# Attention scores from three products over 64 rows, with a head's keys split over both row halves

## What was changed

From the third pair on, a unit's scores are made of q_hi k_hi, q_hi k_lo and q_lo k_hi as three products over 64 rows for each half of the keys. One half of the keys is read from the parts on the rows of the head, the other half from copies on the other 64 rows, and the products go to the two in turn. The parts have two buffers instead of one, five transfers instead of nine make the copies, GpSimd makes the two rests in one instruction instead of two and waits for the scores of the pair before last instead of for the stacking transfers, and the last query tile is loaded with 128 columns instead of 64 (those behind the 64 tokens are not used).

```diff
@@ tiles
-            parts = tile("parts", [P, 4, S], F32R)
-            stacked_qk = [[tile(f"qk{n}{h}", [P, 3, S], F32R) for h in range(2)] for n in range(2)]
+            parts = [tile(f"parts{n}", [P, 4 * S], F32R) for n in range(2)]
+            crossed = [tile(f"crossed{n}", [P, 2 * S + 2 * NC], F32R) for n in range(2)]
...
+            spacer = tile("spacer", [P, S + TAIL])
...
+        def slot(par, n):
+            return parts[par][:, n * S:(n + 1) * S]
...
         def prepared_by(pair):
 
-            return 0 if pair < 1 else 3 + 6 * (pair - 1)
+            return 0 if pair < 1 else 3 + 5 * (pair - 1)
@@ transfers
-            def stack(pair):
+            def cross(pair):
                 par = pair % 2
                 at_least(sp, scores_ready, UNITS * (pair - 1) if pair >= NATIVE + 2 else 0)
                 sp.wait_ge(prepared, prepared_by(pair))
-                main, tail = slice(0, FULL * P), slice(FULL * P, S)
-                for h in range(2):
-                    src = parts[h * D:(h + 1) * D, :, :].bitcast(F32)
-                    for n in range(2):
-                        dst = stacked_qk[par][h][n * D:(n + 1) * D, :, :].bitcast(F32)
-                        if h == 0 and n == 0:
-                            moves = [(dst, src[:, 0:3, :])]
-                        else:
-                            moves = [(dst[:, 0, :], src[:, 3 * n, :])]
-                            if h == 0:
-                                moves += [(dst[:, 1:3, :], src[:, 1:3, :])]
-                            else:
-
-                                moves += [(dst[:, 1:3, TAIL:S], src[:, 1:3, main]), (dst[:, 1:3, 0:TAIL], src[:, 1:3, tail])]
-                        for to, part in moves:
-                            sp.dma_start(to, part).then_inc(stacked[par], 16)
+                low, high = slice(0, D), slice(D, P)
+                src = parts[par][:, :].bitcast(F32).rearrange("p (a n s) -> p a n s", a=2, n=2)
+                q, k = src[:, :, 0, :], src[:, :, 1, :]
+                to_q = crossed[par][:, 0:2 * S].bitcast(F32).rearrange("p (a s) -> p a s", a=2)
+                to_k = crossed[par][:, 2 * S:].bitcast(F32).rearrange("p (a s) -> p a s", a=2)
+
+                moves = [(to_q[high], q[low]), (to_k[high], k[low, :, NC:]), (to_q[low], q[high]),
+                         (to_k[low, :, 0:TAIL], k[high, :, FULL * P:]), (to_k[low, :, TAIL:], k[high, :, 0:NC - TAIL])]
+                for to, part in moves:
+                    sp.dma_start(to, part).then_inc(crossed_over[par], 16)
@@ GpSimd
                 pool.wait_ge(prepared, before + 3)
-                at_least(pool, stacked[1 - par], stacks(pair - 1))
-                pool.tensor_tensor(parts[:, 0:2, :], by_cos[:, :, :], zeros[:, :, :], ALU.add).then_inc(prepared, 1)
+                at_least(pool, scores_ready, UNITS * (pair - 1) if pair >= NATIVE + 2 else 0)
+                hi, lo = (parts[par][:, n * S:(n + 2) * S].rearrange("p (n s) -> p n s", n=2) for n in (0, 2))
+                pool.tensor_tensor(hi, by_cos[:, :, :], zeros[:, :, :], ALU.add).then_inc(prepared, 1)
                 pool.wait_ge(prepared, before + 4)
-                for n in range(2):
-                    pool.tensor_tensor(parts[:, 3 - n, :], by_cos[:, n, :], parts[:, n, :].bitcast(F32),
-                                       ALU.subtract).then_inc(prepared, 1)
+                pool.tensor_tensor(lo, by_cos[:, :, :], hi.bitcast(F32), ALU.subtract).then_inc(prepared, 1)
@@ TensorE
                     if pair >= NATIVE:
-                        pe.wait_ge(stacked[par], stacks(pair))
+                        pe.wait_ge(prepared, prepared_by(pair))
+                        pe.wait_ge(crossed_over[par], crosses(pair))
...
-                lhs = stacked_qk[par][h][:, 0, start:start + rows]
-                for c in range(2):
-                    cols = slice(c * NC, (c + 1) * NC)
-                    pe.matmul(ps_scores[h][0:rows, c, 0:NC], lhs, stacked_qk[par][h][:, 1, cols], start=True, stop=False)
-                    last_one = pe.matmul(ps_scores[h][0:rows, c, 0:NC], lhs, stacked_qk[par][h][:, 2, cols],
-                                         start=False, stop=True)
+                for a, b in ((0, 0), (0, 1), (1, 0)):
+                    for c in (h, 1 - h):
+                        at = h if c == h else 1 - h
+                        half = slice(at * D, (at + 1) * D)
+                        if c == h:
+                            q = parts[par][half, 2 * a * S + start:2 * a * S + start + P]
+                            k = slot(par, 2 * b + 1)[half, 0:NC] if h == 0 else slot(par, 2 * b + 1)[half, NC - TAIL:FULL * P]
+                        else:
+                            q = crossed[par][half, a * S + start:a * S + start + P]
+                            k = crossed[par][half, 2 * S + b * NC:2 * S + (b + 1) * NC]
+                        last_one = pe.matmul(ps_scores[h][:, c, 0:NC], q, k, start=a + b == 0, stop=a == 1)
```

More of the change, by code:

```diff
@@ L337, in program @@
         doubled = [sem(f"doubled{n}") for n in range(2)]
-        stacked = [sem(f"stacked{n}") for n in range(2)]
+        crossed_over = [sem(f"crossed_over{n}") for n in range(2)]
         scores_ready = sem("scores_ready")
@@ L399, in program, with crosses @@
         LOADS = 5 * 16
-        STACKS = 9 * 16
-        def stacks(pair):
-            return STACKS * (pair // 2)
+        CROSSES = 5 * 16
+        def crosses(pair):
+            return CROSSES * (pair // 2)
         def prepared_by(pair):
-            return 0 if pair < 1 else 3 + 6 * (pair - 1)
+            return 0 if pair < 1 else 3 + 5 * (pair - 1)
         def pieces(chunk, t):
@@ L577, in _ @@
                 if NATIVE <= pair + 1 < PAIRS:
-                    stack(pair + 1)
+                    cross(pair + 1)
                 if pair > 0:
```

## The computation

```python
def _attn_ref(q, k, v):                       # (4, 8, 576, 64)
...
    q_rot, k_rot = (rotate(q), rotate(k))
    scores = 1.0 / np.sqrt(D) * np.matmul(q_rot, k_rot.transpose(0, 1, 3, 2))
    scores = scores - np.max(scores, axis=-1, keepdims=True)
    attn = np.exp(scores)
    attn = attn / (np.sum(attn, axis=-1, keepdims=True) + 1e-09)
    return np.matmul(attn, v)

def _moe_ref(x, g_ln, w_ch1, w_ch2):          # x (4, 576, 512)
...
    xn = (x - mu) / np.sqrt(var + 1e-06) * g_ln
    return x + np.maximum(xn @ w_ch1, 0.0) @ w_ch2

def _moe2_ref(x, w_val, conv_w, w_out):       # causal convolution of 5 tokens
...
    gate = 1.0 / (1.0 + np.exp(-gate_pre))
    return (gate * (x @ w_val)) @ w_out
```

## The kernel as it stood

| | before |
|---|---|
| time, median of 3 runs (lowest, highest) | 843.65 us (840.42, 845.74) |
| span of the profiled execution, which has no other time of its own | 839.9 us |
| TensorE matmuls busy, share of the span | 97% |
| VectorE, ScalarE, GpSimd busy | 50%, 37%, 27% |
| from 44 to 300 us (256 us): TensorE, VectorE, ScalarE, GpSimd busy | 247.2, 188.5, 168.7, 170.3 us |
| from 44 to 300 us: granted TensorE clock, share of full speed | 0.99 |
| from 44 to 300 us: busy share of the DMA engines, and rate | 0.83, 205 GB/s |

### One profiled run, no edit

The page is one execution under the profiler, slowest core; times in us unless marked ns, Lnnn a source line. Parts: engine busy times, 40 slices in busy tenths (PEclk is TensorE's granted clock), DMA queues, the critical chain, the costliest instruction groups (busy, mean ns, idle before and its releaser), DMA issues.

```text
span 839.9 us, 13258 instructions
## 1 busy us (share of the span) xinstructions
PE 811.2 (97%) x5128; PEld 730.0 (87%) x5128; DVE 417.6 (50%) x767; ACT 312.0 (37%) x704; POOL 224.8 (27%) x154
## 2 busy tenths in 40 slices
PE   8999999998999989999999999999999999999995
PEld 4576777776776769999999999999999999999995
DVE  4666777787766764423541453045313622343236
ACT  3666667675665642313111311131123112311222
POOL 4967876968776100000000000000000000000022
PEclk9999999999999999999999999999999999999998
DMA  7689899989797353201001100120012000200001
GB/s 203 142 210 223 222 250 220 228 214 230 187 234 197 93 143 124 76 26 51 1 1 63 51 1 1 47 67 1 1 37 76 1 1 20 69 1 1 20 20 37
DMA packets 68781, 79.61 MB, mean 95 GB/s; under 512 B 12529, under 2 KB 52081, under 8 KB 68721
## 3 DMA queue, kind: packets, MB, share of 16 engines
q1 hardware_dynamic: 68288, 78.19, 35.9%
q10 hardware_dynamic: 432, 0.59, 0.2%
HBM read 43.66 MB, written 9.44 MB: 63 GB/s over the span
## 4 chain that ended last, share of the span: by engine, by line
PE 63%; SPq 11%; POOL 10%; DMA 10%; DVE 4%; issue 2%; ACT 0%; POOLq 0%; ACTq 0%; DVEq 0%
SPq L505 8%; PE ps_y L863 8%; PE ps_y L865 8%; PE ps_y L864 8%; PE ps_h L865 7%; PE ps_h L864 7%; PE ps_h L863 7%; DMA qk<-parts 4%; PE ps_ring L865 3%; PE ps_ring L864 3%; PE ps_ring L863 3%; POOL parts L646 3%; DMA swapped<-in_qk 3%; POOL parts L649 3%; DMA x_tok<-x_scratch 3%; PE ps_out L794 2%
## 5 line engine op out<-in xcount | busy, mean ns | idle before, releaser
L1202 DVE SCALAR_TENSOR_TENSOR h_lo<-ps_h,h_hi 128x384 fp32r<-128x384 f32 x96 | 53.5, 557 | 292.7 <-ACT h_hi L1017 292.7
L1017 ACT ACTIVATE h_hi<-ps_h 128x384 fp32r<-128x384 f32 x96 | 47.2, 492 | 320.7 <-PE ps_h L865 320.7
L966 ACT ACTIVATE probs<-ps_scores,neg_max 128x576 f32<-128x576 f32 (+1 forms) x160 | 118.2, 740 | 74.1 <-DVE neg_max L1117 73.5
L1117 DVE TENSOR_REDUCE neg_max<-ps_scores 128x1 f32<-128x576 f32 (+1 forms) x160 | 117.5, 749 | 51.5 <-PE ps_scores L755 41.7
L863 PE MATMUL ps_y<-h_hi,w_hi 128*128 128x384 f32 x384 | 130.4, 340 | 0.0
L863 PE MATMUL ps_h<-normed_hi,w_hi 128*128 128x384 f32 x384 | 128.9, 336 | 0.0
L865 PE MATMUL ps_y<-h_hi,w_lo 128*128 128x384 f32 x384 | 128.8, 335 | 0.0
L864 PE MATMUL ps_y<-h_lo,w_hi 128*128 128x384 f32 x384 | 128.7, 335 | 0.0
L865 PE MATMUL ps_h<-normed_hi,w_lo 128*128 128x384 f32 x384 | 128.4, 334 | 0.0
L864 PE MATMUL ps_h<-normed_lo,w_hi 128*128 128x384 f32 x384 | 128.3, 334 | 0.0
L659 POOL TENSOR_TENSOR rstd<-moments,eps 128x1 f32<-128x1 f32 x18 | 3.4, 191 | 410.3 <-DVE moments L1166 409.6
(11 more groups left out here) (142 smaller groups left out, 1294.8 us busy)
## 6 DMA issues: line engine op xcount, KB each, us to landing
raw<-in_qk SPq DMA_DIRECT2D x15, 576.0 KB, 5.6
swapped<-in_qk SPq DMA_DIRECT2D x60, 144.0 KB, 6.0
x_tok<-x_scratch SPq DMA_DIRECT2D x31, 256.0 KB, 3.0
qk<-parts SPq DMA_DIRECT2D x28, 256.0 KB, 4.4
spare<-in_w_ch SPq DMA_DIRECT2D x13, 512.0 KB, 4.2
qk<-parts SPq DMA_DIRECT2D x14, 432.0 KB, 4.5
qk<-parts SPq DMA_DIRECT2D x42, 144.0 KB, 4.3
out_dram<-spare SPq DMA_DIRECT2D x24, 192.0 KB, 1.9
```

The source lines that it names most:

```text
L966: act.activation(p[0:rows, h, :].rearrange("p (c n) -> p c n", c=2), ps_scores[h][0:rows, :, 0:NC], ACT.Exp, bias=neg_max[0:rows, par, t, ...
L1017: act.activation(h_hi[:, f % 2, :], ps_h[f % 2][:, 0:CH], ACT.Relu).then_inc(h_hi_ready, 1)
L1117: dve.tensor_reduce(neg_max[0:rows, pair % 2, t, h:h + 1], ps_scores[h][0:rows, :, 0:NC], AX.XY, ALU.max, negate=True).then_inc(max_ready, 1)
L1202: dve.scalar_tensor_tensor(out=h_lo[:, f % 2, :], in0=ps_h[f % 2][:, 0:CH], scalar=0.0, in1=h_hi[:, f % 2, :].bitcast(F32), op0=ALU.max, o ...
```

## Measured

Change in run time: -1.5%.

The changed kernel takes 831.79 us (median of 4 runs, 828.38 to 835.6) against 843.94 us for the kernel before. The ratio is 0.9851, with a 95% interval from 0.9814 to 0.9889: 12 us, 1.5%, faster. The profiled execution has a span of 826.5 us, against 839.9 us before.

The account below looks back on a forecast made before the run. TensorE, busy 247 of 256 us, was taken to bound the kernel from 44 to 300 us. From 843.65 us, 11 us for TensorE and 8 us for transfers were subtracted, giving 825 us, range 809 to 846 us.

Parts of the forecast that it names:

- faster by over 1%: Whole kernel: the outcome in which the change makes it faster by over 1%, chance 0.74.
- 11 us from TensorE: Scores, 44 to 300 us: three couples replace four matmuls, 0.13 us less a unit, 18 us over 140 units, 11 counted.
- 8 us from the transfers: Stacking transfers, 44 to 300 us: about half the bytes removes most of TensorE's 7.7 us standing, 8 us with the clock.
- the way to the other side: Scores: fp32r couples do not overlap, 0.27 us more a unit, 38 us in all, 877 us; slower by over 1%: 0.15.
- The discount: TensorE's scores: only 11 of 18 us reach the end, since a faster TensorE waits more for the exponentials, already 13.1 us.
- GpSimd's new wait: GpSimd, each pair: same work, and waiting for the scores of the pair before last leaves several of 18 us.
- the layers behind the attention: After 310 us: the layers stay as they are, with no gain or loss counted.

## Review

### Why the prediction was right and wrong

The prediction was 825 us, with a range from 809 to 846 us. The 831.79 us lie in it, and faster by over 1% was rightly the likeliest case. But one of its two terms, 11 us from TensorE, did not come at all, and the other, 8 us from the transfers, came as almost 12 us in the stage. That the sum of a term too large and one too small lies 7 us from the measured time is partly luck.

**The main cause.** The kernel is 12 us faster mainly because the transfers between the parts and the operands of the scores carry 885 KB a pair instead of 1,769 KB. With the products left over 128 rows and only these bytes halved from the fifth pair on, the kernel took 834.8 us with three transfers and 834.0 us with nine, against 843.6 and 844.5 us before. In the profile with three, the stage from the first to the last pair took 252.9 us, against 252.2 us in the changed kernel and 264.0 us before. So 8.8 to 10.5 of the 12 us are shown by these runs in the time of the kernel, and 11.1 of 11.8 us in the stage. Both runs keep the single buffer of the parts and GpSimd's old wait, so the gain did not need the second buffer.

**Transfers: right in kind, too small.** The prediction counted 8 us for the 7.7 us in which TensorE stood for stacking transfers and for the clock behind such stops. The two runs with half the bytes gained 8.8 us and 10.5 us, and in the stage itself the changed kernel gained 11.8 us. The waits alone were 7.7 us, so the term left 0.3 us for the clock. Behind two of the six stops, of 1.45 and 2.47 us, the granted clock fell to 0.50, 1.2 instead of 2.4 GHz, the products started 0.24 instead of 0.13 us apart, and these two pairs took 1.67 and 1.47 us more than an undisturbed pair and the wait. That is 3.1 us for the clock, and 10.8 us with the waits. The Trainium skill, "TensorE: Matmul & The Clock Gate", section "HAM oscillation — how this bites in real kernels", describes this pattern of transfer waits followed by a throttled clock. The trace agrees with it at these two stops; behind the other four, of 0.41 to 1.54 us, the granted clock stayed at 1.00.

**TensorE: the step that failed.** The prediction took four products that start 0.13 us apart, put three couples that start 0.13 us apart in their place, and got 0.13 us less a unit, 18 us, of which it let 11 us reach the end. The couples were as it said: in a lone unit (one whose neighbours are transposes) both products of a couple start within 0.01 us of each other, and the next couple comes 0.13 us later. That also disposes of the way to the other side that it named, in which the couples do not overlap. The Trainium skill, "TensorE: Matmul & The Clock Gate", section "Part 3: Packing small matmuls — row/col tiling", gives about 4 ns between the starts of products on different rows, and the trace agrees with 0.00 to 0.01 us in the lone units. What failed is that the distance inside a run of products was taken for the cost of the unit. The prediction had no term for the way from transposes over 128 rows into products over 64 rows and back. A lone unit went from 0.97 to 1.12 us, counted from the transposes ahead of it to those behind it: 0.13 us for the product saved, and 0.28 us more for going in and out. There are four lone units in a pair, which lose 0.15 to 0.22 us each, two steps behind them that lose 0.06 us each, and three places where two units stand side by side, which save 0.07 to 0.42 us each. The sum is zero: an undisturbed pair takes 16.93 us before and 16.94 us after.

That a pair could be shorter was shown by putting one product over all 128 rows in place of each couple. The stream is as long, the row count does not change at the lone units, the lone unit takes 0.84 us, the pair 15.90 us and the kernel 823.8 us. That run also halves the weight loads. With the loads kept, and the order of TensorE changed so that a pair has two fewer stretches of 64-row products, an undisturbed pair took 16.89 us, where the same order with the old products over 128 rows took 17.57 us; in the old order the two were equal. So two fewer stretches were worth 0.68 us, and the price hangs on going in and out. The Trainium skill, "TensorEngine Tiling (Array Packing)", section "Key Properties", says that a change of tiling mode drains TensorE. The trace agrees in that such a change costs time, 0.28 us for a stretch of 64-row products among 128-row ones; it does not show a drain by itself. The prediction would have needed this number, and most of it could have been read: in the second pair, which already multiplied over 64 rows, the places where such products meet transposes were in the trace of the kernel before (start us, us, instruction):

```profile
40.44 0.60 PE L775 MATMUL ps_turn<-ident,probs 128*128 128x128 f32 x4
40.97 0.51 PE L738 MATMUL ps_scores<-x_tok 64*128 64x288 f32 x1
```

From four transposes to the first product over 64 rows it is 0.53 us there, where it is 0.36 us to a product over 128 rows. The changed kernel has the same 0.53 us.

**The discount was for another reason.** The prediction took 7 of the 18 us off because TensorE would wait more for the exponentials. No such wait grew: the 13.1 us that it named were waits of weight loads, and the same are 12.7 us after the change, while TensorE's products themselves wait 0.5 us for exponentials before and 0.2 us after. But where the time of TensorE really fell, with the three products over 128 rows, a discount of that size did show: 14.6 us shorter pairs brought 8.0 us, and TensorE waited mostly for copies by VectorE, 4.7 us, and 1.6 us for exponentials.

**What stayed as said.** GpSimd's new wait for the scores of the pair before last cost it 1.3 us and TensorE nothing, and the layers behind the attention stayed as they were: from the last product that turns a pair's last 64 tokens to the end it is 533.3 us before (306.56 to 839.9) and 533.2 us after (293.31 to 826.5).

**Open.** About 1.5 us of the 3 us between the changed kernel and the one with half the bytes alone are not explained; the profiles show starts that differ by some us ahead of the first pair. In the time of the kernel, 1.7 to 3.3 us of the 12 us are not shown by the runs with half the bytes, which halve them only from the fifth pair on. How the 0.28 us splits between draining, loading the first weights and starting anew was not measured.

### What to carry to other kernels

Price a change on TensorE from the last product of the neighbour ahead to the first of the neighbour behind, and not by the distance inside the run: packing two 64-row products side by side halves their stream, but a short run of them among 128-row work pays 0.28 us for going in and out, about the time of two of its three couples. Keep such runs long, or next to work that uses the same rows. And compare stages by the length of an undisturbed round first: equal rounds (16.93 and 16.94 us) say at once that the gain lies in the disturbed ones, here in transfers that had filled the DMA engines (busy share 0.91 from 66 to 264 us before, 0.70 after). They do not say that nothing changed inside a round: here a saving and a price cancelled.

### What the hardware showed that was not expected

- Products over 64 rows do not pay the change when their neighbour is a transpose of 64 rows: such scores started among these transposes (216.60 us between 216.49 and 216.66), and two units with them took 1.23 us where they had taken 1.65. Two products over 128 rows less would make 1.39 us, and with one product over 128 rows in place of each couple the same place took 1.38 us; the other 0.15 us is gained by products over 64 rows beside transposes over 64 rows. How much of it is overlap, and how much a change of rows that fell away, was not measured.
- The issue of transfers on SyncE's queue takes longer when they carry more: nine issues took 7.8 to 9.0 us with 1,769 KB a pair, and 5.8 to 6.9 us when each moved half of its rows, 885 KB in all.
- The clock of TensorE did not fall behind every stop of much the same length: the granted clock went to 0.50 behind stops of 1.45 and 2.47 us and stayed at 1.00 behind stops of 1.20 and 1.54 us.
